# Tags of the kept rows by a gather from a small DRAM table; last expert and bilinear stage by block

**Profile.** The page is one execution under the profiler, slowest core; times in us unless marked ns, Lnnn a source line. Parts: engine busy times, 40 slices in busy tenths (PEclk is TensorE's granted clock), DMA queues, the critical chain, the costliest instruction groups (busy, mean ns, idle before and its releaser), DMA issues.

```text
span 622.2 us, 10348 instructions
## 1 busy us (share of the span) xinstructions
PE 560.4 (90%) x3876; PEld 496.6 (80%) x3877; DVE 368.7 (59%) x910; ACT 274.7 (44%) x571; POOL 40.5 (7%) x51
## 2 busy tenths in 40 slices
PE   0564878899999986999999999999999999999996
PEld 0232555899999984999999998888888888888886
DVE  5999999777667645888888876444422222121211
ACT  5656475712222224777877775443332121321112
POOL 1000000001111116000000000000001000110002
PEclk9867899999999988999999999899999999999999
DMA  8990035493222115566677734222001000010001
GB/s 334 397 337 1 2 152 146 133 309 83 65 62 58 41 30 171 167 241 194 217 239 240 222 123 154 76 77 76 1 1 51 1 0 1 14 39 1 0 1 51
DMA packets 42201, 70.10 MB, mean 113 GB/s; under 512 B 12976, under 2 KB 35248, under 8 KB 41456
## 3 DMA queue, kind: packets, MB, share of 16 engines
q1 hardware_dynamic: 40624, 64.80, 31.7%
q0 software_dynamic: 1536, 4.73, 2.4%
HBM read 52.97 MB, written 16.55 MB: 112 GB/s over the span
## 4 chain that ended last, share of the span: by engine, by line
PE 80%; DVE 13%; ACT 3%; DMA 2%; issue 1%; POOL 0%; SPq 0%; DVEq 0%; ACTq 0%; POOLq 0%
PE psum L1208 25%; PE psum L1181 12%; PE psum L1006 10%; PE psum L1041 10%; PE psum L815 4%; PE psum L649 4%; PE psum L789 3%; DVE region L357 3%; PE psum L819 2%; PE psum L442 2%; DVE region L362 2%; PE psum L834 2%; PE psum L690 1%; DVE region L406 1%; PE psum L945 1%
## 5 line engine op out<-in xcount | busy, mean ns | idle before, releaser
L1223 DVE TENSOR_TENSOR ga<-ga,psum 128x512 f32<-128x512 f32 x36 | 24.8, 688 | 134.1 <-PE psum L1208 134.1
L1227 ACT ACTIVATE gh<-ga 128x512 fp32r<-128x512 f32 x36 | 22.8, 632 | 82.4 <-DVE ga L1223 77.9
L265 PE MATMUL psum<-region,ident 128*128 128x384 f32 (+1 forms) x42 | 23.3, 646 | 39.4 <-ACT region L275 28.4
L1221 ACT ACTIVATE ga<-psum 128x512 f32<-128x512 f32 x36 | 21.5, 598 | 76.3 <-PE psum L1208 76.3
L1041 PE MATMUL psum<-hh,w2h 128*128 128x224 f32 x192 | 54.1, 282 | 0.0
L1006 PE MATMUL psum<-xh,w1h 128*128 128x224 f32 x192 | 52.9, 275 | 1.3 <-DVE xl L955 1.3
L1006 PE MATMUL psum<-xh,w1l 128*128 128x224 f32 x192 | 52.8, 275 | 0.8 <-issue 0.8
L1006 PE MATMUL psum<-xl,w1h 128*128 128x224 f32 x192 | 52.7, 274 | 0.0
L1041 PE MATMUL psum<-hh,w2l 128*128 128x224 f32 x192 | 52.6, 274 | 0.0
L1041 PE MATMUL psum<-hl,w2h 128*128 128x224 f32 x192 | 52.5, 273 | 0.0
L265 PEld LDWEIGHTS psum<-region,ident 128*128 128x128 f32 x42 | 10.3, 262 | 48.6 <-issue 21.0
(11 more groups left out here) (185 smaller groups left out, 1475.3 us busy)
## 6 DMA issues: line engine op xcount, KB each, us to landing
raw<-w SPq DMA_DIRECT2D x14, 1536.0 KB, 6.9
sorted_x<-region SPq DMA_DIRECT2D x8, 579.0 KB, 11.2
queries<-qk SPq DMA_DIRECT2D x4, 1152.0 KB, 17.4
xrow<-sorted_x SPq DMA_DIRECT2D x7, 579.0 KB, 3.9
region<-x_rows SPq DMA_DIRECT2D x14, 288.0 KB
queries<-w SPq DMA_DIRECT2D x2, 1536.0 KB, 10.8
x_rows<-region SPq DMA_DIRECT2D x5, 576.0 KB, 2.8
region<-a SPq DMA_DIRECT2D x2, 1152.0 KB, 8.6
```

Source lines behind the costliest of these rows:

```text
L265: nc.tensor.matmul(x, ident[:], x0[:, cut], start=True, stop=False)
L1221: m = act.done(ss.activation(ga[f % 2][:], ba[:, 0:TT], ACT.Copy))
L1223: m = dve.done(tt(ga[f % 2][:], ga[f % 2][:], bb[:, 0:TT], ALU.mult))
L1227: m = act.done(ss.activation(gh[f % GB3][:], ga[f % 2][:], ACT.Copy))
```

**Timings so far.**

- median of 3 runs: 623.33 us (621.14 to 624.69)
- profiled execution, its own time: 623.43 us
- its span in the profile: 622.2 us
- TensorE matmul busy (PE): 560.4 us, 90%
- TensorE weight load busy (PEld): 496.6 us, 80%
- VectorE busy (DVE): 368.7 us, 59%
- ScalarE busy (ACT): 274.7 us, 44%
- GpSimd busy (POOL): 40.5 us, 7%
- DMA, mean over the span: 113 GB/s
- mean granted TensorE clock: 0.969

**Task.**

```python
# x: (1536, 384) from the attention stage; E = 8, F = 1024, capacity = 384
expert_idx = np.argmax(x @ w_gate, axis=1)
gate_w = softmax(x @ w_gate)[arange(N), expert_idx]
# the first 384 tokens of each expert are kept, in order
h = np.maximum(np.einsum('ecd,edf->ecf', disp, w1), 0.0)
y = np.einsum('ecf,efd->ecd', h, w2)
out[i] = gate_w[i] * y[expert_idx[i], pos[i]]      # for kept tokens, else 0
# bilinear layer, d_ff = 1536
return (out @ w_a) * (out @ w_b) @ w_out
```

**Patch.**

- The tags are no longer turned with each tile, nor copied to `tags`, nor turned behind expert 7. Instead the two tag columns of the kept part of `sorted_x` are copied, DRAM to DRAM, to `kept_tags`, issued behind the weight groups 1 and 2 of the bilinear stage. VectorE works out from the experts' counts which row of that table each of the 1536 output rows has, and GpSimd gathers the tags with twelve indirect DMAs of 128 rows. VectorE makes `back` and `gate2` from them in block 10 of the first bilinear tile.
- The last expert does the second half of its matmuls block by block of output columns, with a mark for each; the evictions wait for their own block, and the first bilinear matmuls for the block of `y` that they read.
- What waited for `m_rows` ahead of the bilinear stage now waits in front of the first eviction of results.

```diff
--- before.py
+++ after.py
@@ -111,6 +111,7 @@
         bank = [psum[:, i, :] for i in range(8)]
 
         sorted_x = nc.dram_tensor("sorted_x", (E, N, ROW), F32, kind="Internal").ap()
+        kept_tags = nc.dram_tensor("kept_tags", (E, CAP, 2), F32, kind="Internal").ap()
         x_rows = nc.dram_tensor("x_rows", (P, L, C2), F32, kind="Internal").ap()
         wg_sb = sb("wg_sb", [P, KC, E])
         ident = sb("ident", [P, P])
@@ -870,10 +871,9 @@
             w1h, w1l = (sb(n_, [P, KC, F], F32R, at=exp_r, side="right") for n_ in ("w1h", "w1l"))
             xh, xl = (sb(n_, [P, KC, CAP], F32R, at=exp_r, side="right") for n_ in ("xh", "xl"))
             xrow = sb("xrow", [P, XT_N, ROW], F32, at=exp_r, side="right")
-            tags = sb("tags", [2, N + CAP], F32, at=exp_r, side="right")
             used = 2 * KC * (F + CAP) + XT_N * ROW
-            assert 2 * KC * F2 <= used and used + N + CAP <= 3 * KC * F2 - GF * KC * P
-            sb("apart", [P, 4 * KC * F2 - used - N - CAP], F32, at=exp_r, side="right")
+            assert 2 * KC * F2 <= used <= 3 * KC * F2 - GF * KC * P
+            sb("apart", [P, 4 * KC * F2 - used], F32, at=exp_r, side="right")
             w2h, w2l = (sb(n_, [P, NF, DM], F32R, at=exp_r, side="right") for n_ in ("w2h", "w2l"))
             raw1 = raw[0][:, :].rearrange("p (c f) -> p c f", c=KC)
             raw2 = raw[1][:, :].rearrange("p (f n) -> p f n", f=NF)
@@ -926,9 +926,16 @@
         GA = KC * GF * P
         GO = GF * DM
         extra = sb("raw2", [P, 2 * GA + GO], F32, at=ctx)
+        at_row = sb("at_row", [P, NT])
+        past = sb("past", [P, NT, E])
+        source = sb("source", [P, NT], I32)
+        tag = sb("tag", [P, NT, 2])
+        skip, edge = (sb(n_, [P, E]) for n_ in ("skip", "edge"))
         pool.wait(pe_done, dve_done)
-        m_tags = pool.done(g.memset(tags[:], FAR))
         g.wait_ge(s_sc, 16 * TAU)
+        pool.done(g.memset(tag[:], FAR))
+        m_at = pool.done(g.iota(at_row[:], pattern=[[P, NT]], base=0, channel_multiplier=1,
+                                allow_small_or_imprecise_dtypes=True))
         for x in (yh, yl):
             m_y0 = pool.done(g.memset(z32(x[:, :, 0:N]), 0.0))
 
@@ -940,17 +947,14 @@
 
         def turn_tile(i, b):
 
-            nc.tensor.transpose(b[0:2, KC * P:(KC + 1) * P], xrow[:, i, DM:ROW], ident[:])
             for c in range(KC):
                 m = nc.tensor.transpose(b[:, c * P:(c + 1) * P], xrow[:, i, c * P:(c + 1) * P], ident[:])
             return pe.done(m)
 
-        def split_tile(i, b, m_turned, at):
+        def split_tile(i, b, m_turned):
             s_ = b[:, 0:KC * P].rearrange("p (c t) -> p c t", c=KC)
             act.wait(m_turned)
-            act.done(ss.activation(xh[:, :, i * P:(i + 1) * P], s_, ACT.Copy))
-            m = act.done(ss.activation(tags[:, i * P:N + (i + 1) * P][:, bass.ds(at, P)], b[0:2, KC * P:(KC + 1) * P],
-                                       ACT.Copy))
+            m = act.done(ss.activation(xh[:, :, i * P:(i + 1) * P], s_, ACT.Copy))
             dve.wait(m)
             return dve.done(tt(xl[:, :, i * P:(i + 1) * P], s_, z32(xh[:, :, i * P:(i + 1) * P]), ALU.subtract))
 
@@ -960,13 +964,12 @@
             nc.tensor.matmul(bank[i][:, 0:CAP], ident[:], ident[:].unsqueeze(1).broadcast_to([P, XT_N, P]),
                              start=True, stop=True)
         pe.wait(m_first)
-        act.wait(m_tags)
         m_t0 = []
         for i in range(XT_N):
             nc.tensor.wait_ge(s_row0[i], 16)
             m_t0.append(turn_tile(i, bank[4 + i]))
         for i in range(XT_N):
-            m_x0 = split_tile(i, bank[4 + i], m_t0[i], 0)
+            m_x0 = split_tile(i, bank[4 + i], m_t0[i])
         sp.wait_ge(pe.sem, m_t0[-1][1])
         load_rows(1)
         PART = 224
@@ -1029,17 +1032,32 @@
             m_h = [(dve, dve.n - 2 * NF + 2 * f + 2, dve.reg is not None) for f in range(NF)]
             m_hid = (pe, pe.n, pe.reg is not None)
             tiles = 0 if last else XT_N
-            m_p = (pe, pe.n + tiles + 1, pe.reg is not None)
+            m_p = [(pe, pe.n + (c + 1 if last else tiles + 1), pe.reg is not None) for c in range(KC)]
             m_t = [(pe, pe.n + i + 1, pe.reg is not None) for i in range(tiles)]
             m_x = [(dve, dve.n + 3 * i + 3, dve.reg is not None) for i in range(tiles)]
+
+            def w2_mm(cols, f, c):
+                for i, (wx, xx) in enumerate(((w2h, hh), (w2h, hl), (w2l, hh))):
+                    m = nc.tensor.matmul(bank[YB0 + c][:, 0:cols], wx[:, f, c * P:(c + 1) * P], xx[:, f, 0:cols],
+                                         start=f == 0 and i == 0, stop=f == NF - 1 and i == 2)
+                return m
+
+            def by_block(cols):
+                for f in range(NF // 2):
+                    pe.wait(m_h[f])
+                    for c in range(KC):
+                        w2_mm(cols, f, c)
+                for c in range(KC):
+                    for f in range(NF // 2, NF):
+                        pe.wait(m_h[f])
+                        m = w2_mm(cols, f, c)
+                    assert pe.done(m) == m_p[c]
 
             def mm(cols):
                 for f in range(NF):
                     pe.wait(m_h[f])
                     for c in range(KC):
-                        for i, (wx, xx) in enumerate(((w2h, hh), (w2h, hl), (w2l, hh))):
-                            m = nc.tensor.matmul(bank[YB0 + c][:, 0:cols], wx[:, f, c * P:(c + 1) * P], xx[:, f, 0:cols],
-                                                 start=f == 0 and i == 0, stop=f == NF - 1 and i == 2)
+                        m = w2_mm(cols, f, c)
                     i = f // 2
                     if f % 2 and i < tiles:
                         if i:
@@ -1048,25 +1066,25 @@
                             nc.tensor.wait_ge(s_row, (e + 1) * 16)
                         assert turn_tile(i, bank[7]) == m_t[i]
                 pe.done(m)
-            sized(n, mm)
+            sized(n, by_block if last else mm)
             act.wait(m_hid)
             if last:
                 begin_bilinear()
             else:
-                at_next = nc.scalar.value_load(first[0:1, bass.ds(e + 1, 1)], min_val=0, max_val=N)
                 nc.scalar.wait_ge(s_w1, (e + 2) * 16)
                 w1_marks[0] = []
                 for f in range(NF):
                     w1_marks[0].append(split(*piece1(f)))
                     if f % 2 and f // 2 < tiles:
-                        assert split_tile(f // 2, bank[7], m_t[f // 2], at_next) == m_x[f // 2]
+                        assert split_tile(f // 2, bank[7], m_t[f // 2]) == m_x[f // 2]
                 row_marks[0] = (m_t[-1], m_x[-1])
-            act.wait(m_p)
+            m_y = []
             for c in range(KC):
+                act.wait(m_p[c])
                 m = act.done(ss.activation(yh[:, c, bass.ds(at_act, CAP)], bank[YB0 + c][:, 0:CAP], ACT.Copy))
                 dve.wait(m)
-                m_y = dve.done(tt(yl[:, c, bass.ds(at_dve, CAP)], bank[YB0 + c][:, 0:CAP],
-                                  z32(yh[:, c, bass.ds(at_dve, CAP)]), ALU.subtract))
+                m_y.append(dve.done(tt(yl[:, c, bass.ds(at_dve, CAP)], bank[YB0 + c][:, 0:CAP],
+                                       z32(yh[:, c, bass.ds(at_dve, CAP)]), ALU.subtract)))
             return m_y
 
         def sp_wait(mark):
@@ -1115,7 +1133,7 @@
                 load2(e + 2)
 
         per = 2 * NF + NF + KC + XT_N
-        nc_loop(nc, trip, E - 2, (pe, dve, act), {id(pe): NF + 1 + XT_N, id(dve): per, id(act): per + XT_N}, ENG)
+        nc_loop(nc, trip, E - 2, (pe, dve, act), {id(pe): NF + 1 + XT_N, id(dve): per, id(act): per}, ENG)
 
 
         def split_ab(f):
@@ -1140,21 +1158,32 @@
         trip(E - 2, False)
         for i in range(1, NRING):
             load_group(i)
+        s_kept = sem("s_kept")
+        sp.dma_start(kept_tags, sorted_x[:, 0:CAP, DM:ROW]).then_inc(s_kept, 16)
         exp_r.close()
         for n_ in ("wah", "wal", "wbh", "wbl"):
             lazy[n_] = sb(n_, [P, NF2, KC, P], F32R, at=bl, side="right")
-        m_tagged = (act, act.n, False)
         m_y = outputs(E - 1, True)
-        pe.wait(m_tagged)
-        tag = bank[7][:, 0:2 * NT].rearrange("p (i c) -> p i c", c=2)
+        kept, fst = total[:, :, 0], total[:, :, 2]
+        dve.wait(m_at)
+        dve.done(vv.tensor_copy(edge[:, 0:E - 1], fst[:, 1:E]))
+        dve.done(tt(edge[:, E - 1:E], fst[:, E - 1:E], kept[:, E - 1:E], ALU.add))
+        dve.done(vv.tensor_scalar(skip[:, 0:E - 1], kept[:, 0:E - 1], -1.0, float(CAP), ALU.mult, ALU.add))
+        m = dve.done(vv.memset(skip[:, E - 1:E], float(2 * E * CAP)))
+        dve.wait(m)
+        D_(tt(past[:], at_row[:].unsqueeze(2).broadcast_to([P, NT, E]),
+              edge[:].unsqueeze(1).broadcast_to([P, NT, E]), ALU.is_ge))
+        D_(tt(past[:], past[:], skip[:].unsqueeze(1).broadcast_to([P, NT, E]), ALU.mult))
+        D_(vv.tensor_reduce(out=gate2[:], in_=past[:], axis=AXX, op=ALU.add))
```

(31 more changed lines are left out.)

**After the run.** The kernel now needs 0.66% less time.

| | before | after |
|---|---|---|
| median of 12 runs each | 623.15 us (620.76 to 626.30) | 619.99 us (617.16 to 621.00) |
| ratio to before | | 0.9934, 95% interval 0.9913 to 0.9955 |
| profiled execution, span | 622.2 us | 619.7 us |
| TensorE matmuls | x3876 | x3840 |
| mean granted clock | 0.969 | 0.961 |

By the ratio, the change takes away 0.66% or 4.1 us (2.8 to 5.4); the two medians are 3.2 us apart. The median fell into the predicted range; the likeliest case, 6.5 us, lies outside the interval of the gain.

The account below looks back on a forecast made before the run. TensorE was taken as the bound from about 246 us to the end. The terms 2.3 + 0.3 + 2.1 + 1.8 = 6.5 us took 623.3 to 616.8 us, range 614.2 to 620.4.

Parts of the forecast that it names:

- the predicted range: Whole kernel: 614.2 to 620.4 us after the change; chances faster 0.86, same 0.09, slower 0.05.
- the likeliest case: Whole kernel: 6.5 us less, from 623.3 to 616.8 us.
- three gains: Tag transposes gone, 2.3 + 0.3 us; gap before the bilinear stage, 2.1 us; clock after it, up to 1.8 us.
- Tag transposes in the loop: Expert loop: 21 extra tag transposes of 0.11 us each leave TensorE's chain, 2.3 us less.
- ScalarE's tag copy in front of expert 0: Before expert 0: the copy behind three tag transposes, which themselves wait for transfers, also goes, about 0.3 us less.
- The gap in front of the bilinear stage: Last expert to bilinear stage: twelve tag transposes and serial evictions; 2.1 us goes, 0.2 to 0.3 us stays.
- The clock behind the gap: First 36 bilinear matmuls: clock 0.83 after the gap, 10.21 us; without the gap up to 1.8 us comes back.
- What was added costs nothing: VectorE instructions, twelve GpSimd gathers and the small-piece copy: wanted only some 60 us later, so nothing counted.
- The prediction's main worry: Copy or gathers delay a weight group or tags beyond block 10; TensorE waits some 10 us, 627 us; slower 0.05.
- that nothing else moves: From about 246 us on, only changes to TensorE's own queue or its few gaps count.

**Why the prediction was right in its direction and too high in its size.**

The prediction named three gains, each on TensorE's own queue, and their sum, 6.5 us. Measured were 4.1 us (2.8 to 5.4). The main cause of the measured gain is the order by block at the end of the last expert: with that part alone, the kernel took 620.36 us against 624.3, ratio 0.9954 (0.9928 to 0.9980), 2.9 us by the ratio. In its profile the gap in front of the bilinear stage shrank from 2.3 to 0.83 us, and the 36 matmuls behind it took 8.60 us where they had taken 10.21. With the gather part alone it took 622.68 us, ratio 0.9973 (0.9946 to 1.0000), 1.7 us. That the whole brought 4.1 us and not 6.5 goes with a slow clock in expert 0, which the change brought in: 2.8 to 3.0 us in the profiles, some 2 us in the timed runs.

**Tag transposes in the loop, 2.3 us: right.** Experts 2 to 6 took 86.84 us in the chain of before and 85.26 after, 0.32 us an expert, three times 0.107. TensorE ran there without a pause, so what left its queue left the time.

**ScalarE's tag copy in front of expert 0, 0.3 us: right in kind, 0.2 in size.** From the landing of the third tile of rows to the first hidden matmul there were 1.95 us and are now 1.76.

**The gap in front of the bilinear stage, 2.1 us: right.** Expert 7's end to the bilinear start went from 2.3 us to none, and 0.14 us came back where the third block of `y` is waited for (two matmuls start 0.37 us apart there, where their neighbours are 0.235 apart). Net 2.2. (The first 36 matmuls took 8.65 us where 36 at full clock take 8.38; most of that difference is not this wait, as with the gather alone, which waits for all of `y` ahead of them, they took 8.62.) The reason held: with each block's matmuls bundled at the end, two of three evictions run under matmuls.

**The clock behind the gap, 1.8 us: 1.6 to 1.7 came, but the reason did not hold up.** The prediction took the slow clock (0.83 over the first 36 bilinear matmuls, 10.21 us) for a result of the pause. These matmuls do take 8.65 us now. But with the gather alone the pause stayed, and they took 8.62 us with a clock of 1.00. In the two profiles of kernels that had both the old tags and the old order they took 10.2 us. Those two had the twelve tag transposes (0.9 us) at the start of the stretch and stood still for 1.5 us; with the gather alone TensorE stood still for all of 2.4 us. So the longer pause was the one without the slow clock, in one profile, and what decides is open.

**What was added costs nothing: right for the copy and the gathers.** The copy was issued at 384.0 us and had landed when the first gather started, at 404.5 us: some 20 us for 24 KB, part of them behind the weights issued ahead of it. The gathers took until about 424 us, and the tags were first used at 454.7 us. TensorE did not pause in that time. The prediction's main worry was that the copy would delay a weight group until TensorE waits for it. The delay did come: the group issued behind the copy took 10.8 to 12.8 us to land where it had taken 3.2 to 4.6. The wait did not, as the group was not needed so soon. The Trainium skill, in "DMA: Bandwidth & Descriptors", section "Why small descriptors are slow (HBM only)", says that each packet of a DRAM transfer carries a fixed overhead that small ones do not spread over many bytes; the trace agrees, with the DMA engines 98% busy over 7.5 us while they moved 3 GB/s.

**The step that failed: that nothing else moves.** Beyond the 0.3 us for ScalarE's copy, the sum had no term for the stretch in front of expert 0, where the change takes three transposes and three ScalarE copies away. In both profiles of the changed kernel and in that of the gather alone, expert 0's first 72 hidden matmuls took 11.1 to 11.3 us, at a clock of 0.50 for the first of them. In every profile of a kernel with those six instructions (the kernel before, the order by block alone, the kernel before with more dummy matmuls, the changed kernel with only those six put back) they took 8.30 us; in the changed kernel with four more dummy matmuls too. That is 3 slow profiles of 3 against 5 fast of 5, and 2.8 to 3.0 us on the critical path, about the size of what was missing from 6.5 us. Putting the six instructions back made the changed kernel shorter, 618.17 us beside 619.45 in the same comparison (means 617.6 and 619.6), though it had more to do. That these six instructions matter is shown by this run; how they hold the clock up is open.

How much of the shortfall this is in the timed runs is less sure. With the six instructions back the medians moved by 1.3 us, the means by 2.0 and the ratios by 2.2 us, and not by 2.8, so in some executions expert 0 may have run the other way. The mean clocks make that unlikely for the changed kernel: it had none above 0.970 in 24 timed executions, where with the six instructions or four more dummy matmuls 8 of 17 had 0.971 to 0.974. In the kernel before, four more dummy matmuls cost 2.0 us (626.09 us, ratio 1.0032), which is unexplained: its only profile is of the shortest of twelve executions, and the slow ones may have had a slow expert 0 too. The busy time of TensorE ahead of the fall does not tell the two cases apart either (2.56 us of 5 with the fall, 2.45 without). The Trainium skill, in "TensorE: Matmul & The Clock Gate", Part 1, section "What's actually happening", says that the slow clock is the default, that recent activity releases it, and that where the activity falls against the monitor's own count varies from run to run. The rows agree as far as they go: the fall comes in or just behind a stretch in which TensorE is partly idle, never in the part of the loop where it is always busy.

A second difference works the other way and is unexplained: in the chain of before, expert 1 has 0.85 us of "issue" (TensorE idle with nothing in the trace that it waits for) in the middle of its hidden layer, and 0.3 to 0.4 us of slower matmuls behind it, 1.2 us together. A pause of about the same length (0.7 us; the trace names a VectorE eviction as its end) came in the kernel before with more dummy matmuls. It was not there in either profile of the changed kernel, in those of the two parts alone, or in that of the changed kernel with dummies, and with the first tags put back only 0.1 us of it. The order by block alone leaves the loop as it was and had no such pause, so the change need not be what took it away. Between the profile before and the second one of the changed kernel, 1.0 us of 4.1 comes from here (expert 1 was 1.2 us longer than the experts behind it before, and 0.2 after). No experiment was made on it. Without this 1.0 us, without the 2.9 us of slow clock in expert 0 and without the 0.4 us by which the second profile of the changed kernel reached expert 0 later, these two profiles are about 6.4 us apart, close to the predicted 6.5.

**What to carry to other kernels.**

Where one engine is without a pause for most of the span, count what leaves its queue instruction by instruction, and at a seam between stages look for the order that finishes one output block early, so that its eviction runs under the matmuls of the next. Before summing up, look at each stretch in which TensorE is half idle and ask how the clock stands there in the trace: a change that only removes small work from it can cost a slow start of the next stage. Index and tag traffic can be moved off the critical engine to a gather at little risk if the trace shows tens of microseconds until it is needed, and also until the transfers queued behind it are needed. Where a kernel's executions differ by more than the effect looked for, see first which of them the profile shows.

**What the runs showed of the hardware.**

- Six small instructions in front of a dense stage (three transposes of 0.11 us, three ScalarE copies of 0.25 us) went with whether its first 72 matmuls took 8.30 or 11.1 to 11.3 us.
- A pause of TensorE of 1.5 us, behind 0.9 us of twelve small transposes, was followed by a clock of 0.50, from 1.0 and 1.2 us into the matmuls behind it, in two profiles; one of 2.4 us was followed by 1.00 all through, in one profile.
- A DRAM to DRAM copy of 3,072 pieces of 8 bytes took some 20 us from its issue behind two weight groups, with the DMA engines 98% busy at 3 GB/s over 7.5 us of them; a weight group issued behind it took 10.8 to 12.8 us to land and not 3.2 to 4.6.
- Two profiles of the same program reached expert 0 at 246.87 and 248.81 us, with clocks of 0.69 and 0.54 over 230 to 245 us: of the spread between runs, 1.9 us can come from there alone.
